# Row buffers, broadcast banks and the order of five engines in the recurrent stage of a fused kernel

## The edit

- `kr` and `vr` have three buffers, so a load of pair j waits for what was made of pair j-3. Rows of pair 2 are issued in the opening, ahead of the route weights.
- The decay `d` of a pair, broadcast over the partitions, lay in bank 3 and in the second half of bank 5, which the updates share; now its last block lies in bank 4. The waits of `cast_d`, `cast_f` and `updates` follow.
- VectorE clamps pair j+2 ahead of the state scan of pair j+1. The steps of the normaliser (j of 4 and 5) stand behind the weighing, ahead of clamp and scan. It also gates tile 1 of `xn`, which GpSimd did.
- GpSimd masks pair j+1 before it makes the values of pair j+2.
- SyncE: `og[1]` is loaded early, the first weights ahead of stores 2 and 3, and the early `rb` spreads ahead of `load_route`. Rows go ahead of `kq` for pairs 5 to 7.
- TensorE: the broadcast of `cast_f(j + 2, 2)` goes ahead of `updates(j + 1)`, and the opening is ordered anew.

```diff
-        kr = [att.place(f"kr{u}", [P, 2 * NC, D], F32) for u in range(2)]
-        vr = [att.place(f"vr{u}", [P, 2 * NC, D], F32) for u in range(2)]
+        kr = [att.place(f"kr{u}", [P, 2 * NC, D], F32) for u in range(3)]
+        vr = [att.place(f"vr{u}", [P, 2 * NC, D], F32) for u in range(3)]
...
             def load_rows(j):
-                u = j % 2
-                if j >= 2:
-                    sp.wait_ge(kw_done, 2 * j - 2)
-                    sp.wait_ge(v1_ready, j - 1)
+                u = j % 3
+                if j >= 3:
+                    sp.wait_ge(kw_done, 2 * j - 4)
+                    sp.wait_ge(v1_ready, j - 2)
...
             load_kq(2)
+            load_rows(2)
...
             load_route_half(0)
-            load_rows(2)
+            sp.dma_start(og[1][:, :, :], o_t[1]).then_inc(og_second, 16)
             load_kq(3)
             load_rows(3)
             load_kq(4)
             load_rows(4)
+            load_route_half(1)
             store_pair(0)
-            load_route_half(1)
+            load_rows(5)
             load_kq(5)
-            load_rows(5)
             store_pair(1)
+            load_rows(6)
             load_kq(6)
-            load_rows(6)
-            store_pair(2)
-            load_kq(7)
-            load_rows(7)
-            store_pair(3)
             for u in range(2):
                 load_in(u, u)
                 load_out(u, u)
+            store_pair(2)
+            load_rows(7)
+            load_kq(7)
+            store_pair(3)
             store_normaliser(0, 0, EARLY, 1, rden_early)
+            sp.wait_ge(rden_early, 16)
+            for piece in spreads(0, EARLY):
+                spread(0, piece, rb_first if piece[0] == 0 else rb_early)
             sp.wait_ge(w_route_done, 1)
             for u in range(2):
                 load_route(u, u)
-            sp.dma_start(og[1][:, :, :], o_t[1]).then_inc(og_second, 16)
-            sp.wait_ge(rden_early, 16)
-            for piece in spreads(0, EARLY):
-                spread(0, piece, rb_first if piece[0] == 0 else rb_early)
             store_pair(4)
...
             for j in range(PAIRS - 1):
+                mask(j + 1)
                 if j + 2 < PAIRS:
                     inputs(j + 2)
-                mask(j + 1)
-                if j + 2 < PAIRS:
                     keys(j + 2)
...
-            output_gate(0, 1)
...
             for j in range(PAIRS - 1):
                 queries(j + 1)
                 carries(j + 1)
                 weigh(j + 1)
-                states(j + 1)
                 if j == 4:
                     normaliser(0, slice(0, 16 * EARLY), (1, 2), 0)
+                if j == 5:
+                    normaliser(0, slice(16 * EARLY, P), (3,), 1)
                 if j + 2 < PAIRS:
                     clamp(j + 2)
+                states(j + 1)
                 if j == 5:
-                    normaliser(0, slice(16 * EARLY, P), (3,), 1)
                     open_tile(0)
+                    open_tile(1)
...
-                pe.matmul(ps[:, 3, P:FILL], d_pick, d_parts[:, P:FILL], start=True, stop=True)
-                pe.matmul(ps[:, 5, 256:256 + S - FILL], d_pick, d_parts[:, FILL:S], start=True, stop=True).then_inc(d_cast, 1)
+                pe.matmul(ps[:, 3, :], d_pick, d_parts[:, P:P + FILL], start=True, stop=True)
+                pe.matmul(ps[:, 4, 0:P], d_pick, d_parts[:, P + FILL:S], start=True, stop=True).then_inc(d_cast, 1)
...
+                if between is not None:
+                    cast_f(*between)
                 if j + 1 < PAIRS:
                     updates(j + 1)
-                if between is not None:
-                    cast_f(*between)
...
             cast_d(0)
-            pe.wait_ge(cast_read, cast_number(0, 1))
-            keep_running(8, 4)
-            for k in range(KT):
-                cast_f(1, k)
+            keep_running(8, 5)
+            cast_f(1, 0)
+            cast_f(1, 1)
             updates(0)
-            keep_running(4, 3)
+            cast_f(1, 2)
+            keep_running(3, 3)
```

More of the change, by code:

```diff
@@ L329, in build_program @@
         kq_loaded = [sem(f"kq_loaded{u}") for u in range(3)]
-        rows_loaded = [sem(f"rows_loaded{u}") for u in range(2)]
+        rows_loaded = [sem(f"rows_loaded{u}") for u in range(3)]
         pair_free, result_seen = sem("pair_free"), sem("result_seen")
@@ L693, in inputs @@
             def inputs(j):
-                u = j % 2
-                pool.wait_ge(rows_loaded[u], 32 * (j // 2) + 32)
+                u = j % 3
+                pool.wait_ge(rows_loaded[u], 32 * (j // 3) + 32)
                 if j >= 3:
@@ L705, in keys @@
                 u = j % 2
-                pool.wait_ge(rows_loaded[u], 32 * (j // 2) + 32)
+                pool.wait_ge(rows_loaded[j % 3], 32 * (j // 3) + 32)
                 if j >= 2:
@@ L711, in keys @@
                     ends = d_w[u][:, h, :].rearrange("p (c t) -> p c t", t=P)[:, 0:NC - 1, P - 1]
-                    pool.tensor_tensor(kw[u][:, h * NC:h * NC + NC - 1, :], kr[u][:, h * NC:h * NC + NC - 1, :],
+                    pool.tensor_tensor(kw[u][:, h * NC:h * NC + NC - 1, :], kr[j % 3][:, h * NC:h * NC + NC - 1, :],
                                        ends.unsqueeze(2).to_broadcast([P, NC - 1, D]), ALU.mult).then_inc(kw_done, 1)
@@ L734, in normalise @@
             def normalise(b, k):
-                pool.wait_ge(z_done, KT - 1 + k)
+                pool.wait_ge(z_done, k + 1)
                 pool.wait_ge(rb_second[k], 16 * TILE_SPREADS[k])
@@ L1194, in carries @@
                     dve.wait_ge(carry_zeroed, 2)
-                ends = ps[:, 3, :].rearrange("p (c t) -> p c t", t=P)[:, 1:4, P - 1]
-                dve.tensor_copy(carry[u][:, :, 1:4], ends.unsqueeze(1).to_broadcast([P, V1, 3]))
-                dve.tensor_copy(carry[u][:, :, 4], ps[:, 5, 256 + P - 1:256 + P].to_broadcast([P, V1])).then_inc(carry_done, 1)
+                ends = ps[:, 3, :].rearrange("p (c t) -> p c t", t=P)[:, :, P - 1]
+                dve.tensor_copy(carry[u][:, :, 1:NC - 1], ends.unsqueeze(1).to_broadcast([P, V1, NC - 2])).then_inc(carry_done, 1)
                 dve.wait_ge(qd_done, j + 1)
@@ L1228, in queries @@
                     dve.wait_ge(pv_done, j - 1)
-                dve.tensor_tensor(qd[u][:, P:FILL], kq[j % 3][:, 1, P:FILL], ps[:, 3, P:FILL], ALU.mult)
-                dve.tensor_tensor(qd[u][:, FILL:S], kq[j % 3][:, 1, FILL:S], ps[:, 5, 256:256 + S - FILL], ALU.mult).then_inc(qd_done, 1)
+                dve.tensor_tensor(qd[u][:, P:P + FILL], kq[j % 3][:, 1, P:P + FILL], ps[:, 3, :], ALU.mult)
+                dve.tensor_tensor(qd[u][:, P + FILL:S], kq[j % 3][:, 1, P + FILL:S], ps[:, 4, 0:P], ALU.mult).then_inc(qd_done, 1)
             def normaliser(b, rows, pairs, before):
@@ L1248, in normalise @@
             def normalise(k):
[L1249 to L1252, removed]
+                dve.wait_ge(z_first, k + 1)
                 dve.wait_ge(rb_first, 16 * FIRST_SPREADS)
@@ L1281, in _ @@
             weigh(0)
+            clamp(1)
             states(0)
-            clamp(1)
             for j in range(PAIRS - 1):
@@ L1634, in cast_f @@
                     else:
-                        pe.wait_ge(cast_read, cast_number(0, 1))
+                        pe.wait_ge(d_read, 1)
                 if j >= 2:
-                    if k == 0:
-                        pe.wait_ge(cast_clamped, j)
-                    elif k == 1:
+                    if k < 2:
                         pe.wait_ge(d_read, j)
@@ L1652, in cast_d @@
                     pe.wait_ge(d_split, 1)
-                    pe.wait_ge(cast_read, cast_number(0, 0))
+                    pe.wait_ge(cast_read, cast_number(0, 1))
                 elif j == 1:
                     pe.wait_ge(d_read, 1)
-                    pe.wait_ge(state_done, 1)
+                    pe.wait_ge(cast_clamped, 2)
                 else:
                     pe.wait_ge(cast_read, cast_number(j, 1))
-                    pe.wait_ge(state_done, j)
+                    pe.wait_ge(cast_clamped, j + 1)
                 d_pick = pick[:, :, :].rearrange("p n m -> p (n m)")[:, 2 * j * P + HALF:(2 * j + 1) * P + HALF]
-                pe.matmul(ps[:, 3, P:FILL], d_pick, d_parts[:, P:FILL], start=True, stop=True)
-                pe.matmul(ps[:, 5, 256:256 + S - FILL], d_pick, d_parts[:, FILL:S], start=True, stop=True).then_inc(d_cast, 1)
+                pe.matmul(ps[:, 3, :], d_pick, d_parts[:, P:P + FILL], start=True, stop=True)
+                pe.matmul(ps[:, 4, 0:P], d_pick, d_parts[:, P + FILL:S], start=True, stop=True).then_inc(d_cast, 1)
             def score(j, h, c):
@@ L1690, in updates @@
                     pe.wait_ge(state_done, j)
-                pe.wait_ge(d_read, j + 1)
                 pe.wait_ge(v1_ready, j + 1)
@@ L1776, in _ @@
                     if j + 2 < PAIRS:
-                        cast_f(j + 2, 0)
                         if j == 0:
@@ L1780, in _ @@
                             keep_running(6, 7)
```

(1 more changed line is left out.)

## What the kernel has to compute

```python
# 1. gated linear recurrence: batch 2, heads 8, S 768, D 40
for t in range(S):
    m_new = np.maximum(f_gate[:, :, t] + m, i_gate[:, :, t])
    f_stab, i_stab = np.exp(f_gate[:, :, t] + m - m_new), np.exp(i_gate[:, :, t] - m_new)
    m = m_new
    C = f_stab * C + i_stab * outer(v[t], k[t])        # D x D for each head
    n = f_stab * n + i_stab * k[t]
    denom = np.maximum(np.abs(n . q[t]), 1.0)
    y[t] = sigmoid(o_gate[t]) * (C @ q[t]) / denom
# 2. x = softplus(y @ w_in) @ w_out       1536 x 320, 2048 wide
# 3. top-1 of 8 experts: out = gate * sigmoid(..) * relu(x @ w1[e]) @ w2[e], 1024 wide
```

## Where the time went without the edit

| what | value |
|---|---|
| device time, median of 3 (lowest to highest) | 412.64 us (412.49 to 417.89) |
| the profiled execution | 411.74 us, its span 410.0 us |
| mean granted TensorE clock | 0.984 of full speed |
| busy: PE, DVE, ACT, POOL | 388.5, 273.7, 235.6, 193.0 us |
| DMA | 61.94 MB, mean 151 GB/s |

### Its profile

How to read it: one execution, slowest core, us unless ns; L and a number is a source line. 1 busy time by engine, 2 the same in 40 slices (tenths; PEclk the granted TensorE clock), 3 DMA queues, 4 the chain that set the end, 5 groups by cost and what they waited for, 6 DMA issues and landing times.

```text
span 410.0 us, 9654 instructions
## 1 busy us (share of the span) xinstructions
PE 388.5 (95%) x2793; PEld 362.6 (88%) x2794; DVE 273.7 (67%) x576; ACT 235.6 (57%) x443; POOL 193.0 (47%) x232
## 2 busy tenths in 40 slices
PE   6998999689999999999999999999999999999883
PEld 6887888589999999999999999987799898999773
DVE  6965577767765678676885788688547856326741
ACT  7865667555455565464554675395256856525840
POOL 6237454344655766424433446012633783622581
PEclk9998999799999999999999999999999999999998
DMA  8975877326233222225357367731517994821110
GB/s 227 232 237 183 220 204 244 126 87 189 74 110 110 81 66 73 72 65 176 108 152 223 108 174 211 253 136 47 199 37 284 331 339 165 311 71 35 31 35 14
DMA packets 32997, 61.94 MB, mean 151 GB/s; under 512 B 9198, under 2 KB 23537, under 8 KB 32834
## 3 DMA queue, kind: packets, MB, share of 16 engines
q1 hardware_dynamic: 31090, 56.05, 45.0%
q0 software_dynamic: 1808, 5.31, 4.0%
q10 hardware_dynamic: 64, 0.15, 0.1%
HBM read 54.64 MB, written 5.85 MB: 148 GB/s over the span
## 4 chain that ended last, share of the span: by engine, by line
PE 68%; DMA 7%; SPq 6%; issue 6%; DVE 5%; POOL 4%; ACT 3%; DVEq 1%; ACTq 0%; POOLq 0%
PE ps L1831 6%; PE ps L1833 6%; PE ps L1832 6%; DMA vr<-v_rows 5%; PE ps L1795 5%; PE ps L1797 5%; PE ps L1796 5%; PE ps L2009 4%; PE ps L2011 4%; PE ps L2010 4%; PE ps L1942 3%; PE ps L1944 3%; PE ps L1943 3%; PE ps L1989 3%; PE ps L1800 2%
## 5 line engine op out<-in xcount | busy, mean ns | idle before, releaser
L999 ACT ACTIVATE soft<-ps 128x384 f32<-128x384 f32 x64 | 31.5, 493 | 68.7 <-PE ps L1800 67.0
L747 POOL TENSOR_TENSOR win_lo<-win_raw,win_hi 128x256 fp32r<-128x256 f32 x32 | 24.3, 759 | 85.7 <-DVE win_hi L1301 84.7
L1316 DVE SCALAR_TENSOR_TENSOR gsum<-ps,soft 128x384 f32<-128x384 f32 x64 | 35.6, 557 | 41.2 <-ACT soft L1007 40.9
L1831 PE MATMUL ps<-wout_hi,ghi 128*128 128x336 f32 x192 | 61.0, 318 | 0.1
L1833 PE MATMUL ps<-wout_hi,glo 128*128 128x336 f32 x192 | 60.7, 316 | 0.0
L1832 PE MATMUL ps<-wout_lo,ghi 128*128 128x336 f32 x192 | 60.7, 316 | 0.0
L1795 PE MATMUL ps<-xhi,win_hi 128*128 128x384 f32 x124 | 42.4, 342 | 1.6 <-DVE gsum L1316 1.2
L1797 PE MATMUL ps<-xhi,win_lo 128*128 128x384 f32 x124 | 41.9, 338 | 0.0
L1796 PE MATMUL ps<-xlo,win_hi 128*128 128x384 f32 x124 | 41.9, 338 | 0.0
L2009 PE MATMUL ps<-split,hthi 128*128 (+1 forms) x120 | 38.3, 320 | 2.7 <-DVE htlo L1487 2.7
L2011 PE MATMUL ps<-split,htlo 128*128 (+1 forms) x120 | 37.1, 309 | 0.0
(11 more groups left out here) (276 smaller groups left out, 1002.9 us busy)
## 6 DMA issues: line engine op xcount, KB each, us to landing
e1raw<-w_e SPq DMA_DIRECT2D x24, 512.0 KB, 4.8
e2raw<-w_e SPq DMA_DIRECT2D x16, 640.0 KB, 5.8
win_raw<-w_in SPq DMA_DIRECT2D x32, 192.0 KB, 2.7
wout_raw<-w_out SPq DMA_DIRECT2D x32, 160.0 KB, 2.1
kq<-kq_t SPq DMA_DIRECT2D x16, 240.0 KB
wout_t<-w_out_t SPq DMA_DIRECT2D x2, 1024.0 KB, 10.1
kr<-k_rows SPq DMA_DIRECT2D x8, 240.0 KB, 7.1
vr<-v_rows SPq DMA_DIRECT2D x8, 240.0 KB, 9.5
```

What stands on the lines that cost most here:

```text
L1316: dve.scalar_tensor_tensor(half(gsum, hf), ps[:, hf, 0:S // 2], 0.0, half(soft, hf), ALU.max, ALU.add).then_inc(g_done, 1)
L1831: pe.matmul(o, ghi[u][:, cols], wout_hi[u][:, :], start=opens, stop=False, skip_group_check=True)
```

## Forecast, written ahead of the run

TensorE was taken to bound most pairs of the recurrence, the first 80 us, so only waits reaching it count. Gains of 2.8 + 0.9 = 3.7 us gave 409.0 us, range 405.5 to 412.0 us.

## Measured

New time over old: 1.0072, so slower.

The change made the kernel slower by a little. In the first set of runs its median was 414.35 us against 411.45 us, the ratio to the kernel before 1.0072 with a 95% interval of 1.0044 to 1.0099; in a second set of runs it was 413.36 against 412.06 us, ratio 1.0033 (0.9996 to 1.007). The profiled run took 412.57 us with a span of 410.8 us. Runs of one kernel spread over 5 us and more, so the two traces (spans of 410.0 and 410.8 us) tell where time went, and the ratios how much; the medians are over all runs, while the ratios leave disturbed runs out, so the two can differ by a few tenths of a per cent.

What follows compares the result with a forecast made beforehand.

Steps and rivals of the forecast that it cites:

- the row buffers and the mask remove 2.8 us at pair 1: Recurrence, pair 1: TensorE's 1.55 us wait for GpSimd's mask and 1.28 us of slow products go, 2.8 us together.
- the sum: Whole recurrence: 2.8 us at pair 1 plus 0.9 us at the end, 3.7 us gained.
- the second term: End of recurrence: earlier clamp and SyncE's new order bring ScalarE's output copy forward 0.6 to 1.3 us, counted as 0.9.
- the other pairs are full on TensorE and gain nothing from clamps or banks: Recurrence, pairs outside the two places where waits reach TensorE: TensorE is full, so no gain was counted.
- The way to slower that was named: DMA, 10 to 20 us, 0.98 busy: added rows and gates make pairs 1 to 3 late by 5 us, about 414 us.
- The second round trip of the normaliser: End of recurrence: it holds VectorE 2.94 us, starts earlier by about as much as the copy, and shouldn't eat the gain.
- The doubt about it: Normaliser's second round trip: whether it comes forward by the whole sum of 3.7 us was what the forecast was least sure of.

## Afterwards

### Why the prediction was wrong

The forecast was 409.0 us, a gain of 3.7 us on the 412.64 us then known; measured were 414.35 us against 411.45 us for the kernel before. The main cause is the part of the change that moves loads ahead in SyncE's order: 1152 KB of batch 1's gates, the second half of `wout_t`, and the first weights of the feed-forward part. They hold back the stores of finished pairs, for which ScalarE and VectorE wait, and TensorE behind them. With SyncE's order alone put back, and everything else changed, the kernel took 410.55 us, 0.9966 of the kernel before (0.9926 to 1.0006), where the change as a whole has 1.0072 (1.0044 to 1.0099) and, in a second set of runs, 1.0033 (0.9996 to 1.007), whose interval this one overlaps by 0.001. In the traces the loop starts at 83.55 us instead of 87.11 us. With that order alone added to a kernel that had only the row buffers and the new place of the mask, the ratio rose from 0.9975 to 1.0122, and the two intervals do not touch (0.9935 to 1.0016 and 1.0059 to 1.0185, the second from only 6 executions, and on another chip, each against the kernel before on the same chip).

How it comes about, in the traces. SyncE hands out the loads and stores in one line. In the changed kernel it stood 7.06 us at the issue of the second half of `wout_t` (1.24 us before), and the store of pair 0's output behind it went out at 33.39 us; in the old order, with all else of the change, it goes at 29.54 us. And what is issued lands later, which is what parts the changed kernel from the one before, where this store went out no sooner (33.80 us): its `den` took 8.9 us to land instead of 2.6 us. The first weights took 11.6 us, at another time of the kernel, and had taken 3.1 us; the last store of pair 2's `den`, right behind them, took over 11 us. The Trainium skill, "DMA: Bandwidth & Descriptors", in the section "Two DMAs through the same engine are not ordered", says that within one queue of one DMA engine the descriptors start in the order in which they were queued; so a store has to wait until the loads ahead have started. The trace agrees in that stores behind a backlog of loads are the late ones: from 20 to 30 us the DMA engines are 1.01 busy at 307 GB/s in the changed kernel, 0.80 and 242 GB/s before, and the store issued next took 8.9 us instead of 2.6 us. Two engines then wait: ScalarE 2.06 us for the store of `xn`, as it needs that stage buffer for the output of pair 2, and VectorE 3.48 us for `den`, with the clamp of pair 6 behind it in the changed order of VectorE. TensorE is idle 2.55 us for that clamp and runs at a granted clock of 0.62 and 0.70 for the next two stretches of 5 us, 1.2 GHz for much of them, where the kernel before had 1.00. The step from pair 5 to 6 takes 2.8 us more than before and that from 6 to 7 3.2 us more. Most of it comes back at the end, where TensorE waits less and keeps its full clock.

Point by point:

- That the row buffers and the mask remove 2.8 us at pair 1 was right in mechanism and size. The idle 1.55 us and the slow products are gone (1.51 us instead of 2.79 us), and with this part alone pair 3 began 3.06 us sooner. Its worth in time was measured as about 1 us, with an interval from a gain of 2.7 us to a loss of 0.7 us, so the 2.8 us did not reach the total as the sum had it.
- The step that failed is the second term, 0.9 us at the end of the recurrence, where TensorE waits for ScalarE's copy of an output: "SyncE's new order should bring that copy forward by some 0.6 to 1.3 us". It took loads moved forward as free, and the stores as unmoved. The copy came at 78.38 us instead of 74.76 us; with SyncE's old order alone put back it came at 71.66 us, and at 71.84 us with nothing but the row buffers and the mask, so all that was changed on the engines, the place of the clamp among it, moved it by 0.2 us. TensorE's own wait for it did shrink, from 3.18 to 1.85 us, and the last exponential's wait for the clamp grew from 2.25 to 3.33 us.
- That "the other pairs are full on TensorE and gain nothing from clamps or banks" was true of the kernel before, but it was read as if it meant that they could lose nothing. A full engine shows no slack of its own, and says nothing of how near the stores of other pairs are to holding it up.
- The way to slower that was named, rows and keys of pairs 1 to 3 late by 5 us behind a crowded stretch from 10 to 20 us, put the crowding near the right place (the DMA engines were 1.01 busy from 20 to 30 us) and on the wrong transfers. That it gave 414 us, close to the measured time, is luck. Rows and keys had the third buffer, and no engine waited for them in the changed kernel's trace. The late ones were stores of 3 to 120 KB behind the loads.
- The second round trip of the normaliser did not hold the start of the feed-forward part: VectorE no longer waited for `rb` there, since the rest of the recurrence had become later. The doubt about it was right all the same: in the two kernels that kept SyncE's old order, with the recurrence ahead, VectorE waited 3.44 and 3.66 us for it, where it had waited 2.94 us.
- A cost that was not seen at all lies in the opening. The last block of `d` in bank 4 makes the first broadcast wait 0.56 us for ScalarE's reads of that bank. In this trace TensorE had already been idle 0.66 us for VectorE at 10.5 us, ahead of anything that the change moved on TensorE, and the clock was 0.84 from 10 to 20 us instead of 1.00; pair 2 began 1.85 us late. Where that earlier gap was missing, in the kernel with SyncE's old order, the clock stayed at 1.00 and pair 2 began 0.93 us late. With the old opening put back alone 1.2 us of it came back, and was lost at once to a store that ScalarE now waited 4.35 us for instead of 2.06 us. It is a real cost in the trace, but not the cause of the result: the kernel with the old SyncE order keeps the new opening and is not slower than before, and the one with the old opening, the row buffers and the new SyncE order is slower.

What stays open: which of the three moved loads weighs most (they were only moved together, and with them the order of rows and keys and the place of the `rb` spreads), and why so little of the row buffers' 3 us reaches the total. With them alone the loop started 2.5 us sooner and the span was 1.0 us shorter; what follows the start of the loop took 323.3 to 324.9 us in the eight traces, so a shorter recurrence does not simply move all that follows. Moving only the first normaliser step behind the scan removed VectorE's wait and the low clock from the trace (loop at 82.88 us), but its ratio of 1.0019 (0.998 to 1.0058) can't be told from that of the changed kernel beside it, 1.0033 (0.9996 to 1.007).

### What to carry to other kernels

Before a load is moved forward in a shared order, ask which stores now stand behind it and which engine needs their buffers or their data back; a load that was late and hurt no one had been paying for their speed. Look at the time from issue to landing of the small stores, not only at that of the load that was moved. And when a wait for a transfer is met in one place, shortening the work ahead of it only lengthens the wait, as the opening showed; the release time has to move.

### What the runs showed of the hardware that was not expected

- The issue of a load is not always short for SyncE. The same two issues of `wout_t` took 1.24 us in the kernel before, 7.06 us in the changed one and 9.16 us in the kernel with only the row buffers and the new order. From 25 to 30 us, within both long issues, the DMA engines were 0.96 and 1.07 busy; from 35 to 40 us, within the short one, 0.67. Whatever stands behind in SyncE's order waits along.
- Short gaps of TensorE can go with a lower clock. Three traces have a gap of 0.58 to 0.71 us near 10.4 us (for `f_sum`) and one of 0.56 to 0.57 us near 16 us (ahead of the first broadcast of `d`), and a mean granted clock of 0.83 to 0.84 from 10 to 20 us; a fourth (the one with SyncE's old order) has only the second gap, and a clock of 1.00. Whether the first gap makes the difference was not tested.
